# Four groups of 128x128 turns moved from TensorE to a DRAM round trip and VectorE, in a fused attention, MLP and token-mixing kernel

## The diff under test

The turns of the token weights, of the layer norm's tiles 4 to 11, of the tiles 0 to 7 of layer 2's result and of the tiles 0 to 10 of `u` leave TensorE. A tile that is in SBUF is written to DRAM and read back in four loads, each of which places 32x32 squares (runs of 128 bytes) so that VectorE's transpose, which turns each 32x32 square in place, completes the 128x128 turn. The token weights come from their inputs in the same kind of loads, eight for each tile. Token weights are turned, split and saved in steps 33 to 44 of layer 2, and all twelve mixing steps fetch them. ScalarE issues the saves. The turns of the first four layer norm tiles, of tiles 8 to 11 of layer 2's result and of the last `u` stay on TensorE.

```diff
+    ln_split = nc.dram_tensor("ln_split", [TT - CT, P, D], F32, kind="Internal").ap()
+    x2_split = nc.dram_tensor("x2_split", [TT - CT, P, D], F32, kind="Internal").ap()
+    u_split = nc.dram_tensor("u_split", [TT - 1, P, D], F32, kind="Internal").ap()
...
+    ln_sq = [at(f"ln_sq{i}", [P, D], F32, 26112 + 12288 + 2048 * i) for i in range(2)]
+    ln_sq += [at("ln_sq2", [P, D], F32, LOW + 5 * 2048)]
+    x2_sq = [at("x2_sq0", [P, D], F32, LOW + 4 * 2048), at("x2_sq1", [P, D], F32, XT + 73728)]
+    u_sq = at("u_sq", [P, D], F32, XT + 16384)
...
+    TOK_FIRST = 2 * FT + 1
     LATE = CT
     MIX_STEPS = TT + 1
     LAST = TT - 1
@@ -203,6 +218,7 @@
 
     LEAD = N_GROUPS // B
     TURNED = LEAD + GROUPS
+    LN_CENTRES = {8: CT, 9: CT + 1, 11: CT + 2, 12: CT + 3}
     LN_STEPS = {9: CT, 10: CT + 1, 12: CT + 2, 13: CT + 3}
...
+    def square(tile, sj):
+
+        return tile[SQUARE * sj:SQUARE * (sj + 1), :].rearrange("p (k ti c) -> p k ti c", k=KD, c=SQUARE)
...
-    def tok_bank(m, ri, g):
-
-        return banks[g] if m else banks[4] if g == 0 else banks[6 - ri]
+    def tok_step(s):
+
+        n = s - TOK_FIRST
+        return (n // 2, n % 2) if 0 <= n < 2 * ST else None
+
+    def y_bank(m):
+        return ps_y[m % 2] if m else banks[4]
...
+            def trip_ln(n):
+
+                sp.wait_ge(ln_centred, n + 1)
+                sp.dma_start(ln_split[n - CT], ln_buf(n)).then_inc(ln_out, 16)
+                if n < 2 * CT:
+                    sp.wait_ge(mm1_done, 3)
+                else:
+                    sp.wait_ge(x2_done, 1)
+                if n >= CT + 2:
+                    sp.wait_ge(ln_turned, n - 1 if n < 2 * CT else n)
+                sp.wait_ge(ln_out, 16 * (n - CT + 1))
+                for sj in range(P // SQUARE):
+                    sp.dma_start(square(ln_square(n), sj), squares(ln_split[n - CT])[sj]).then_inc(ln_came(n)[0], 16)
+
+            def trip_x2(t):
+
+                sp.wait_ge(x2_done, t + 1)
+                sp.dma_start(x2_split[t], x[:, t, :]).then_inc(x2_out, 16)
+                if t >= 1:
+                    sp.wait_ge(x2_turned, t)
+                sp.wait_ge(x2_out, 16 * (t + 1))
+                for sj in range(P // SQUARE):
+                    sp.dma_start(square(x2_square(t), sj), squares(x2_split[t])[sj]).then_inc(x2_back, 16)
...
+            def trips(s):
+
+                c, q = s // FT, s % FT // BODY
+                if c == 0 and s - 1 in LN_CENTRES:
+                    trip_ln(LN_CENTRES[s - 1])
+                if c >= 1 and s % BODY == 2:
+                    trip_x2(CT * (c - 1) + q)
+                if c == 1 and s % BODY == 2:
+                    trip_ln(2 * CT + q)
             for s in range(5, 2 * FT):
                 load_w(s + 2, s % 2)
+                trips(s)
...
             def load_tok(m, slot):
 
                 if past(m, 2):
-                    sp.wait_ge(tok_turned, 4 * (m - 1))
+                    sp.wait_ge(tok_turned, 2 * (m - 1))
                 for ri, w in enumerate((w_tok_r, w_tok_i)):
-                    sp.dma_start(tok_raw[:, slot, ri], w[bass.ds(m % ST * P, P), :]).then_inc(tok_in[slot], 16)
-
-            sp.wait_ge(mm1_done, 2 * FT)
-            load_tok(0, 0)
-            load_tok(1, 1)
+                    rows = w[bass.ds(m * P, P), :].rearrange("(ti r) (c sj cc) -> sj r c ti cc", r=SQUARE, sj=P // SQUARE, cc=SQUARE)
+                    for sj in range(P // SQUARE):
+                        sp.dma_start(tok_raw[SQUARE * sj:SQUARE * (sj + 1), slot, ri].rearrange("p (c ti cc) -> p c ti cc", c=ST, cc=SQUARE),
+                                     rows[sj]).then_inc(tok_in[slot], 16)
+
             for m in range(2 * FT + 2, STEPS):
                 load_w(m, m % 2)
+                if m == 2 * FT + 2:
+                    sp.wait_ge(mm1_done, 2 * FT)
+                    load_tok(0, 0)
+                if m == 2 * FT + 3:
+                    load_tok(1, 1)
+                trips(m - 2)
+                if tok_step(m - 2) is not None and tok_step(m - 2)[1] and tok_step(m - 2)[0] + 2 < ST:
+                    load_tok(tok_step(m - 2)[0] + 2, tok_step(m - 2)[0] % 2)
+            def fetch_tok(m, slot):
+
+                if m == 0:
+                    for ri in range(2):
+                        sp.wait_ge(tok_saved[ri], 16 * ST)
+                if m == 1:
+                    sp.wait_ge(mm1_done, STEPS)
+                    sp.wait_ge(mm2_done, STEPS - 2)
+                if m >= 2:
+                    sp.wait_ge(y_done, m - 1)
+                sp.dma_start(tokT[slot][:, :, :, :].bitcast(F32).rearrange("p a c n -> p (a c n)"), tok_split[m % ST]).then_inc(tok_back[slot], 16)
+
+            for s in (STEPS - 2, STEPS - 1):
+                trips(s)
+            fetch_tok(0, 0)
             sp.wait_ge(w_hi, STEPS)
             sp.wait_ge(w_lo, STEPS)
             sp.dma_start(ch_raw[:, :, :], ch_v).then_inc(ch_in, 16)
-
-            def save_tok(m, slot):
-
-                sp.wait_ge(tok_lo, 4 * m + 4)
-                sp.dma_start(tok_split[m], tokT[slot][:, :, :, :].bitcast(F32).rearrange("p a c n -> p (a c n)")).then_inc(tok_saved[slot], 16)
-
-            def fetch_tok(m, slot):
-
-                sp.wait_ge(tok_saved[slot], 16 * (ST // 2))
-                sp.wait_ge(y_done, m - 1)
-                sp.dma_start(tokT[slot][:, :, :, :].bitcast(F32).rearrange("p a c n -> p (a c n)"), tok_split[m - ST]).then_inc(tok_back[slot], 16)
-
-            for m in range(ST):
-                if m + 2 < ST:
-                    load_tok(m + 2, m % 2)
-                save_tok(m, m % 2)
-            for m in range(ST, TT):
-                fetch_tok(m, m % 2)
+            fetch_tok(1, 1)
+
+            def trip_u(m):
+
+                sp.wait_ge(u_done, m + 1)
+                sp.dma_start(u_split[m], u[:, m % 2]).then_inc(u_out, 16)
+                sp.wait_ge(u_out, 16 * (m + 1))
+                for sj in range(P // SQUARE):
+                    sp.dma_start(square(u_sq, sj), squares(u_split[m])[sj]).then_inc(u_back, 16)
+
+            for m in range(LAST):
+                trip_u(m)
+                if m + 2 < TT:
+                    fetch_tok(m + 2, m % 2)
...
+            def tok_high(m, ri):
+
+                act.wait_ge(tok_turned, 2 * m + ri + 1)
+                if past(m, 1):
+                    act.wait_ge(tok_saved[ri], 16 * m)
+                c = ST * ri
+                act.activation(tokT[0][:, 0, c:c + ST], tok_flat[:, :].rearrange("p (c n) -> p c n", c=ST),
+                               ACT.Copy).then_inc(tok_hi, 1)
+
+            def save_tok(m, ri):
+
+                act.wait_ge(tok_lo, 2 * m + ri + 1)
+                act.dma_start(tok_split[m].rearrange("p (a c n) -> p a c n", a=2, c=2 * ST)[:, :, ST * ri:ST * (ri + 1)],
+                              tokT[0][:, :, ST * ri:ST * (ri + 1)].bitcast(F32)).then_inc(tok_saved[ri], 16)
...
+                if tok_step(s - 1) is not None:
+                    save_tok(*tok_step(s - 1))
...
-            def x2_turn(t, ln_before):
+            def x2_turn(t):
...
-                if s in LN_STEPS:
-                    ln_turn(LN_STEPS[s])
...
             for s in range(FT, STEPS):
                 c, i, r = s // FT, s // BODY, s % BODY
                 hidden(s, 0)
                 hidden(s, 1)
-                if r == 1:
-                    x2_turn(i - CT, i + CT if c == 1 else TT)
                 project(s - 1, 0)
-                if s == STEPS - 1:
-                    tok_turn(0, 0, 0)
                 project(s - 1, 1)
                 if r == 2:
                     theta(i - CT)
-                if r == 2 and c == 1:
-                    ln_turn(i + CT)
             project(STEPS - 1, 0)
             project(STEPS - 1, 1)
-            tok_turn(0, 0, 1)
...
             def mix_tokens(m, slot, half):
 
-                if m < ST:
-                    pe.wait_ge(tok_lo, 4 * m + 2 * half + 2)
-                elif half == 0:
-                    pe.wait_ge(tok_back[slot], 16 * ((m - ST) // 2 + 1))
                 if half == 0:
+                    pe.wait_ge(tok_back[slot], 16 * (m // 2 + 1))
                     if m >= 2:
                         pe.wait_ge(u_done, m - 1)
                     if m == 0:
                         pe.wait_ge(zs_lo, 2 * ST)
-                        pe.wait_ge(x2_done, TT - CT + 1)
+                        pe.wait_ge(h_lo, STEPS - 1)
                     if m == 1:
                         pe.wait_ge(x2_done, TT)
                 for c in range(ST * half, ST * half + ST):
                     if m == ST:
                         pe.wait_ge(zs_lo, 2 * ST + c + 1)
-                    mm = three(ps_y[slot][:, :], lambda a: tokT[slot][:, a, c], lambda b: zs[:, b, c],
+                    mm = three(y_bank(m)[:, :], lambda a: tokT[slot][:, a, c], lambda b: zs[:, b, c],
...
-                    x2_turn(TT - LATE + j, TT)
-                if j + 1 < ST:
-                    tok_turn(j + 1, (j + 1) % 2, 0)
```

(126 more changed lines are left out.)

## What the kernel has to compute

```python
# layer 1: local attention (window 16) plus 24 block summaries, 8 heads of 64
scores_l = scale * q @ k.T            # kept where |i - j| < 16
scores_s = scale * q @ k_sum.T + log(block)     # k_sum: maximum over blocks of 32
a = softmax([scores_l, scores_s]);  x = a @ [v, v_mean]
# layer 2
xn = (x - mean) / sqrt(var + 1e-6) * g_ln
x = x + maximum(xn @ w_ch1, 0) @ w_ch2          # 512 -> 2048 -> 512
# layer 3
theta = x @ w_theta
y = w_tok_r @ (x * cos(theta)) + w_tok_i @ (x * sin(theta))   # 768 x 768, over the sequence
u = x + y
out = u + maximum(u @ w_ch, 0)
```

## Where the time went without the edit

| | |
|---|---|
| median of 3 runs | 539.4 us (537.4 to 539.56) |
| the profiled execution's own time | 536.74 us |
| its span | 535.0 us |
| TensorE matmuls busy | 523.8 us, 98% |
| VectorE, ScalarE, GpSimd busy | 215.2, 200.7, 210.5 us |
| granted TensorE clock | 1.00 (full, 2.4 GHz) in the whole span |
| chain of waits, share on TensorE | 90% |
| DMA moved | 67.76 MB, 93491 packets, mean 127 GB/s |
| busy share of the 16 DMA engines, 0 to 140 / 340 to 380 / 380 to 440 us | 0.72 / 0.27 / 0.41 |
| the same, 60 to 65 us (mostly square loads of q and k) | 1.03, at 142 GB/s |

### One profiled run, no edit

One profiled execution on the slowest core, in us unless ns is written; L12 is line 12 of the kernel. 1 busy time (PEld: TensorE's weight loads), 2 busy tenths in 40 slices (PEclk: granted clock), 3 DMA queues, 4 the chain that ended last, 5 costly groups with the idle time before them and its releaser, 6 DMA issues.

```text
span 535.0 us, 9219 instructions
## 1 busy us (share of the span) xinstructions
PE 523.8 (98%) x3600; PEld 429.4 (80%) x3600; DVE 215.2 (40%) x586; ACT 200.7 (38%) x406; POOL 210.5 (39%) x186
## 2 busy tenths in 40 slices
PE   7998999999999999999999999999999999999998
PEld 7676877777778788888878888888888887888886
DVE  4788643354431451524243131324454433721112
ACT  2767545444534263435252433332332331400000
POOL 3125735434438555647465937441311120000000
PEclk9999999999999999999999999999999999999999
DMA  9979989322143223132163222220444435535511
GB/s 182 169 182 200 182 180 198 102 80 80 40 158 118 80 79 99 59 119 61 58 196 119 79 80 86 72 87 32 176 178 176 178 137 217 216 138 180 199 53 40
DMA packets 93491, 67.76 MB, mean 127 GB/s; under 512 B 57288, under 2 KB 82120, under 8 KB 91720
## 3 DMA queue, kind: packets, MB, share of 16 engines
q1 hardware_dynamic: 91474, 64.26, 42.0%
q0 software_dynamic: 800, 2.62, 1.3%
q10 hardware_dynamic: 1174, 0.29, 0.4%
HBM read 54.13 MB, written 12.58 MB: 125 GB/s over the span
## 4 chain that ended last, share of the span: by engine, by line
PE 90%; DVE 4%; SPq 2%; DMA 2%; POOL 1%; issue 1%; ACT 1%; DVEq 0%; POOLq 0%
PE bank L808 78%; PE bank L814 4%; PE bank L882 3%; PE bank L918 3%; PE bank L897 2%; DVE x L1386 1%; SPq L337 1%; DMA out<-y_out 1%; PE bank L845 1%; DMA vwin<-in_v 1%; POOL vwin L502 1%; SPq L304 0%; DVE hs L1392 0%; DVE low L1246 0%; PE bank L828 0%
## 5 line engine op out<-in xcount | busy, mean ns | idle before, releaser
L808 PE MATMUL bank<-w2s,hs 128*128 128x512 f32 x576 | 144.8, 397 | 0.5 <-DVE hs L1392 0.5
L808 PE MATMUL bank<-xT,w1s 128*128 128x512 f32 (+1 forms) x588 | 139.9, 384 | 0.0
L808 PEld LDWEIGHTS bank<-w2s,hs 128*128 128x128 f32 x576 | 105.5, 188 | 22.8 <-DVE hs L1392 1.0
L808 PEld LDWEIGHTS bank<-xT,w1s 128*128 128x128 f32 x588 | 106.3, 188 | 20.7 <-DVE xT L1320 0.2
L522 POOL TENSOR_TENSOR w1s<-w_raw,w1s 128x512 fp32r<-128x512 f32 x47 | 61.4, 1307 | 131.0 <-ACT w2s L654 130.7
L808 PE MATMUL bank<-zs,tokT 128*128 128x512 f32 x432 | 103.5, 393 | 0.3 <-DVE x L1386 0.3
L808 PEld LDWEIGHTS bank<-zs,tokT 128*128 128x128 f32 x432 | 80.1, 188 | 16.7 <-issue 0.5
L1392 DVE SCALAR_TENSOR_TENSOR hs<-bank,hs 128x512 fp32r<-128x512 f32 x48 | 33.1, 690 | 133.1 <-ACT hs L707 133.1
L707 ACT ACTIVATE hs<-bank 128x512 fp32r<-128x512 f32 x48 | 28.6, 597 | 121.9 <-PE bank L808 121.9
L524 POOL TENSOR_TENSOR w2s<-w_raw,w2s 128x512 fp32r<-128x512 f32 x48 | 63.6, 1325 | 0.0
L540 POOL TENSOR_TENSOR zraw<-x,turn_k 128x512 f32<-128x512 f32 x12 | 15.5, 1288 | 60.7 <-ACT turn_k L680 60.7
(11 more groups left out here) (116 smaller groups left out, 532.0 us busy)
## 6 DMA issues: line engine op xcount, KB each, us to landing
w_raw<-in_moe_w_ch SPq DMA_DIRECT2D x96, 256.0 KB, 3.0
tok_split<-tokT SPq DMA_DIRECT2D x6, 1536.0 KB, 5.4
tokT<-tok_split SPq DMA_DIRECT2D x6, 1536.0 KB, 6.5
vwin<-in_v SPq DMA_DIRECT2D x15, 176.0 KB
out<-y_out POOLq DMA_DIRECT2D x10, 256.0 KB, 3.5
tok_raw<-in_moe_w_tok_r SPq DMA_DIRECT2D x6, 384.0 KB, 3.1
tok_raw<-in_moe_w_tok_i SPq DMA_DIRECT2D x6, 384.0 KB, 3.8
qk_nat<-in_k SPq DMA_DIRECT2D x10, 192.0 KB, 3.6
```

The lines of the kernel that those rows point to most:

```text
L808: mm = pe.matmul(dst, lhs(a), rhs(b), start=first and i == 0, stop=last and i == 2)
```

## On the chip

Change in run time: +9.4%.

| | before | changed |
|---|---|---|
| median | 538.4 us | 589.01 us |
| ratio | | 1.0942 (95% interval 1.0882 to 1.1002) |
| profiled span | 535.0 us | 588.2 us |
| TensorE matmuls busy | 523.8 us | 523.6 us |
| TensorE idle (span less busy) | 11.2 us | 64.6 us |

A forecast was written before the change was run, and what follows sets the result against it. The prediction took TensorE to bound the kernel wherever the change acts, its matmuls busy 98% of the span. Its sum was 539.4 - 19.8 (turns) + 4 (stalls) = 523.6 us; it predicted 523.5 us, range 516 to 538.

The forecast's parts named there:

- The value of a turn: On TensorE's path in the mixing steps, a turn was taken to cost 0.44 / 4 = 0.11 us, not 0.27 us.
- the 4 us allowed for stalls: Added waits in steps 33 to 44, at the layer norm's trips and at the start of mixing, together 4 us.
- u's trip: Late mixing steps: write, square loads, addition, transpose and split halves take about 9 us, fitting narrowly in a 10.9 us period.
- the tightest spot: Steps 33 to 44: per token tile, 786 KB squares (5.5 us), 1.5 MB save, four weight loads in two 5.5 us steps.
- The way to slower: DMA engines saturate in token phase (10 us stalls), u trip overruns by 1 to 2 us (15 us): 545 us; slower 0.09.
- the whole gain from the turns: Taking 180 turns off TensorE at 0.11 us each was to save 19.8 us.
- 2.0 us from the last store: In the turned u's trip, the write was to take about 2.0 us, as the 256 KB store did.

## Afterwards

### Why the prediction was wrong: the trips of layer 2's result had too little lead in SyncE's order

The main cause of the 50 us: SyncE issues everything in order, and the change put round trips of about 10 us and token loads that wait for VectorE in between the loads that TensorE's work depends on. On the chip the loss was taken apart step by step. Turning layer 2's result on TensorE again gave 554.1 us instead of 589.0 (34.9 us); turning the layer norm there too gave 547.0 (7.1 us more); and moving the token loads one step later in SyncE's order, behind the next step's weights, gave 528.9 (18.1 us more), 2% faster than the kernel before, with the token weights and u still off TensorE. The shares hold for this order of undoing: with all trips kept, the two edits of SyncE's order gave 32 us back by themselves.

- **The value of a turn was right.** The forecast priced a turn by what four of them take in the chain of waits before the change, 0.44 us, and not by the 0.27 us that the record of one matmul shows. With 116 turns gone and the stalls cured TensorE was busy 511.5 us, against 523.8 - 116 x 0.11 = 511.0.
- **The step that failed is the 4 us allowed for stalls** in the token stage (steps 33 to 44), at the layer norm's trips and at the start of mixing together. TensorE's idle time went from 11.2 to 64.6 us: 53.4 us. The trips of layer 2's result had no term of their own in the sum, although they were 40.7 us of it. The forecast weighed only u's trip against the time it had, found it to fit, and let that stand for the others. For layer 2's result the path from the write's issue to the product took 9.9 to 11.2 us for tiles 0 to 6 and 14.1 for tile 7. For tiles 0 to 4 the write was issued 6 to 8 us before TensorE ran out of work, less than the trip takes; it stood behind the loads of a weight buffer, for which SyncE waited up to 9.4 us at once. For tiles 5 and 6, behind 6.4 and 9.1 us of token loads too, it was issued when TensorE had already run dry. Their data had long been ready: tile 5's for 40 us. Issuing the same trips two steps earlier gave 22.8 us back.
- **u's trip was right.** The forecast gave the turned u about 9 us, from its addition to the product, in a period of 10.9 us. In the trace one went from the addition that makes u, at 515.1 us, to the product at 524.3, 9.2 us, and u caused two waits, 2.5 us in all. The mixing steps took 152.0 us instead of 160.5.
- **The token stage was tight, but by order.** The forecast named the token loads, and VectorE's place ahead of the hidden layer, as the tightest spot, and priced them by bytes. What bit was a ring, read in the kernel with layer 2's result and the layer norm turned on TensorE: token loads wait for VectorE, weights wait behind token loads, ScalarE waits for weights with the token copy behind it, VectorE waits for the copy. It turned once in 16.9 us where two steps take 10.9. With one edit of order, no byte less, the waits on layer 2's result (9.8 us) were gone, while the DMA engines were 98% busy or more from 303 to 342 us.
- **The way to slower was named for the wrong mechanism.** The forecast's was saturated DMA engines plus a late u, 545 us. Saturation was not what cost the 18.1 us of the token stage, and u was hardly late.
- **A second price was left out: the clock.** The forecast had no term for it. After a long wait TensorE ran at 1.2 GHz for a while: the 12 matmuls after a wait of 10.7 us took 4.76 us instead of 2.88. Busy time was 523.6 us where 504.0 was due, so 19.6 us, as much as the whole gain from the turns, were paid, nearly all of it this way. The mean granted clock was 0.954. With this the span adds up: 535.0 - 19.8 + 53.4 + 19.6 = 588.2 us.
- **What stays open.** With every trip kept, trips earlier and token loads later, 556.8 us are left. TensorE waits 12.6 us there on the hidden layer and the weights, against 5.4 in the changed kernel, and 4.9 on the layer norm, and the DMA engines were 88% busy from 290 to 370 us. Whether transfers bind there was not settled.

### What to carry to other kernels

Before a turn is moved off TensorE by way of DRAM, write down for every trip when its data is ready, when its issue comes up in the queue's own order, and when the product needs it; bytes per second say nothing about a load that stands behind another load's wait. A load that waits for a buffer belongs behind the loads that already have one, and a trip belongs where its data becomes ready, not where its result is used. A stall of TensorE should be priced with the slow matmuls that follow it: here 53.4 us of added idle time came with 19.6 us of them.

### What the hardware showed that was not expected

- The write that starts a trip landed in 3.3 to 4.8 us for layer 2's result, right behind two weight loads, and in as little as 2.0 us for u, for the same 256 KB. The forecast had taken 2.0 us from the last store.
- The four square loads of a 256 KB tile took 2.6 us to issue one after the other, and the last landed 2.3 us after its own issue. The eight of a token tile took 5.5 to 9.1 us to issue in the changed kernel, more than one takes to land (2.8 us, median).
- VectorE turned a 128x512 tile into PSUM in 0.73 us and a 128x768 one in SBUF in 0.97 us.
- DMA engines with a busy share of 0.98 to 1.01, at 259 to 274 GB/s, did not stop TensorE in the kernel with the better order; at a share of 0.70 over the token stage (295 to 417 us) they went with 30 us of its idle time in the changed kernel.
